# Attention with fused routing: the value product placed behind the next scores, and VectorE's finishing of a head one step later

## The diff under test

In a step of the attention TensorE does scores of block n + 3, then the value product of block n - 3, then the turn of block n. Before it did scores of block n + 3, the turn of block n, the value product of block n - 2. Written out as one stream, the value product of a block and the scores that followed it have changed places; the turns stand where they stood. VectorE finishes the second head of a pair in step 4 of the next pair and not 3, and the first head in step 7 and not 6. In step 7 the block has the order: row minimum of block 0 of the next pair, copy of turned block 7, finish; the row minimum of block 1 of the next pair follows in step 8. Three value products and not two are left behind the last pair.

```diff
@@ VectorE, pair @@
-                    if n == 3 and not first:
+                    if n == 4 and not first:
                         finish(i - 1, 1)
-                    if n == 6:
+                    if n == 7:
                         finish(i, 0)
@@ TensorE, pair @@
                         scores(i, r, n + 3)
                     elif not last:
                         scores(i + 1, 1 - r, n + 3 - STEPS)
+                    if n >= 3:
+                        value_product(i, n - 3)
+                    elif not first:
+                        value_product(i - 1, n - 3 + STEPS)
                     transposes(i, r, n, logits=not last)
-                    if n >= 2:
-                        value_product(i, n - 2)
-                    elif not first:
-                        value_product(i - 1, n - 2 + STEPS)
...
             pair(NP - 1, 1, last=True)
-            for n in range(STEPS - 2, STEPS):
+            for n in range(STEPS - 3, STEPS):
                 value_product(NP - 1, n)
```

## The computation

```python
scores = scale * np.matmul(q, k.transpose(0, 1, 3, 2))
cum = np.cumsum(np.log(np.clip(f, 0.0001, 1.0)), axis=-1)
decay = cum[:, :, :, None] - cum[:, :, None, :]
scores = np.where(causal, -1000000000.0, scores + decay)
scores = scores - np.max(scores, axis=-1, keepdims=True)
attn = np.exp(scores)
attn = attn / (np.sum(attn, axis=-1, keepdims=True) + 1e-09)
x = np.matmul(attn, v)                      # then (tokens, 512)
# experts: argmax of normalised logits; gate * (relu(x @ w1[e]) @ w2[e])
# output:  maximum(x @ w1, x @ w2, x @ w3) @ w_out
```

## The kernel as it stood

| | |
|---|---|
| time, median of 3 runs | 876.9 us (876.85 to 878.28) |
| the profiled execution's own time | 877.21 us |
| its span in the profile | 875.5 us |
| mean granted clock of TensorE | 0.988 |
| PE busy (matmul) | 838.3 us, 96% |
| DVE busy (VectorE) | 420.1 us, 48% |
| ACT busy (ScalarE) | 353.0 us, 40% |
| POOL busy (GpSimd) | 263.5 us, 30% |
| PE's share of the chain that ended last | 95% |

### Profiler output for the unedited kernel

The page is one execution under the profiler, slowest core; times in us unless marked ns, Lnnn a source line. Parts: engine busy times, 40 slices in busy tenths (PEclk is TensorE's granted clock), DMA queues, the critical chain, the costliest instruction groups (busy, mean ns, idle before and its releaser), DMA issues.

```text
span 875.5 us, 16605 instructions
## 1 busy us (share of the span) xinstructions
PE 838.3 (96%) x4967; PEld 762.8 (87%) x4968; DVE 420.1 (48%) x931; ACT 353.0 (40%) x684; POOL 263.5 (30%) x271
## 2 busy tenths in 40 slices
PE   4999999999669999999999999899999999999998
PEld 3999999999558888888888888699999999999996
DVE  5677778778885835629874000155131312213121
ACT  4666666676763443334343443233211212121111
POOL 3333333445245645445655433301010100000000
PEclk9999999999879999999999999999999999999999
DMA  6755556874555635436665110333010100010001
GB/s 160 205 141 143 132 132 174 254 212 105 153 194 179 223 100 193 126 137 215 209 195 182 38 48 25 110 99 106 37 37 36 36 14 25 1 37 1 37 1 37
DMA packets 53126, 98.16 MB, mean 112 GB/s; under 512 B 23704, under 2 KB 27160, under 8 KB 53088
## 3 DMA queue, kind: packets, MB, share of 16 engines
q1 hardware_dynamic: 46192, 80.09, 31.5%
q0 software_dynamic: 3440, 11.27, 4.4%
q10 hardware_dynamic: 3456, 6.29, 1.9%
HBM read 79.67 MB, written 17.97 MB: 112 GB/s over the span
## 4 chain that ended last, share of the span: by engine, by line
PE 95%; ACT 2%; DVE 2%; DMA 1%; issue 1%; POOL 0%; ACTq 0%; DVEq 0%
PE m_psH L1425 16%; PE m_psY L1425 16%; PE o_psU L1675 9%; PE o_psU L1677 9%; PE o_psU L1676 9%; PE psO L883 7%; PE psT L861 5%; PE psS L838 3%; PE o_psD L1677 3%; PE o_psD L1676 3%; PE o_psD L1675 3%; PE psS L839 2%; PE psO L878 2%; PE m_psT L1452 2%; PE psT L893 2%; PE m_psX L1415 1%
## 5 line engine op out<-in xcount | busy, mean ns | idle before, releaser
L1425 PE MATMUL m_psH<-wexp,m_x_high 128*128 x400 | 103.8, 402 | 1.9 <-ACT m_x_high L1363 1.9
L729 ACT ACTIVATE prob<-negs,rowmin 128x128 f32<-128x128 f32 (+2 forms) x144 | 83.4, 580 | 40.8 <-DVE rowmin L558 23.4
L1425 PE MATMUL m_psY<-wexp,m_h_high 128*128 x400 | 97.9, 397 | 1.2 <-ACT m_h_high L1374 1.2
L1675 PE MATMUL o_psU<-x_high,wb_high 128*128 128x384 f32 x288 | 97.5, 339 | 0.0
L1322 POOL TENSOR_TENSOR m_h_low<-hT,m_h_high 128x512 fp32r<-128x512 f32 x48 | 75.9, 1602 | 71.7 <-ACT hT L1375 71.7
L1677 PE MATMUL o_psU<-x_high,wb_low 128*128 128x384 f32 x288 | 96.3, 334 | 0.0
L1676 PE MATMUL o_psU<-x_low,wb_high 128*128 128x384 f32 x288 | 96.2, 334 | 0.0
L974 DVE TENSOR_TENSOR wexp<-raw,wexp 128x1024 fp32r<-128x1024 f32 x60 | 94.7, 1582 | 1.9
L1425 PEld LDWEIGHTS m_psH<-wexp,m_x_high 128*128 128x128 f32 x400 | 74.3, 191 | 17.5 <-issue 2.5
L1425 PEld LDWEIGHTS m_psY<-wexp,m_h_high 128*128 128x128 f32 x400 | 73.4, 188 | 16.1 <-issue 1.4
L1261 DVE CAST wexp<-raw 128x1024 fp32r<-128x1024 f32 x56 | 53.8, 961 | 69.0 <-PE m_psY L1425 69.0
(11 more groups left out here) (195 smaller groups left out, 1779.2 us busy)
## 6 DMA issues: line engine op xcount, KB each, us to landing
raw<-in_w SPq DMA_DIRECT2D x64, 512.0 KB, 4.8
qk_raw<-in_qk SPq DMA_DIRECT2D x64, 288.0 KB, 4.3
ys_dram<-y ACTq DMA_DIRECT2D x24, 256.0 KB, 2.0
vT_sb<-in_vT SPq DMA_DIRECT2D x16, 288.0 KB, 3.8
raw<-in_wf SPq DMA_DIRECT2D x6, 768.0 KB, 4.4
v_sb<-in_v SPq DMA_DIRECT2D x32, 128.0 KB, 2.6
out_rows_dram<-out_rows SPq DMA_DIRECT2D x16, 256.0 KB, 2.0
x_dram<-xall SPq DMA_DIRECT2D x3, 768.0 KB, 5.6
```

The costliest lines, as they stand in the source:

```text
L729: nc.scalar.activation(prob[b][:, 0:keys_of[b]], negs[b][:, :], ACT.Exp, bias=rowmin[b][:, :], scale=-1.0).then_inc(exp_done, 1)
L1425: return nc.tensor.matmul(out, rows[:, c, :], cols, start=start, stop=stop)
L1675: nc.tensor.matmul(out, ah, bh, start=(c == 0), stop=False)
```

## Measured

The kernel now needs 0.62% more time.

The changed kernel is slower. In eight executions of each it took 884.13 us (median; 882.31 to 887.17) and the kernel before 878.66 us (876.08 to 885.11); the ratio is 1.0062 with a 95% interval of 1.0036 to 1.0088, some 5.4 us. The profiled execution took 882.31 us with a span of 880.6 us, against 875.5 us before: 5.1 us more.

What follows compares the result with a forecast made beforehand. The prediction took TensorE to bound the attention and the change to add one wait of 0.48 us at each of 15 passages, 7.2 us on 876.9 us; it forecast 884.0 us, between 878.0 and 887.5.

Steps and rivals of the forecast that it cites:

- What bounds the attention: In the attention: TensorE bounds it, busy in all 40.00 us of the stretch, with VectorE at 30.78.
- Where the wait arises: Ahead of the scores of block 4, on block 1's row minimum, behind copy and first head's finish: about 0.48 us.
- How long VectorE takes: VectorE from 163.33: copy 0.47, finish 1.39, row minimum 0.42, so 165.61, with signals 165.7.
- The way to no slowdown: VectorE's copy and finish half a microsecond sooner, the finish's inner wait closing up: 876.9 us; chance within 0.2% 0.18.
- the new order can only leave the time alone or add waits: TensorE's order in the attention: no matmul is taken away and no wait was there to shorten, so no gain.
- is paid anew at each of the 15 passages: From each pair to the next, TensorE's wait recurs: 15 x 0.48 = 7.2 us.
- The finish of the second head has time: Moved ahead of the row minimum of block 7, which has time; no added wait named.
- The end of the attention: The tail of the attention has its last instructions in the same order, so it adds nothing.

## Review

### Why the prediction was right in the time and wrong in two of its steps

The changed kernel was forecast at 884.0 us, 7.1 us above 876.9; it took 884.13 us, 5.4 us more than the kernel before in eight executions of each (878.66 us, ratio 1.0062). The main cause is a wait of TensorE on VectorE at twelve of the fifteen passages from one pair of heads to the next: TensorE's scores of block 4 need VectorE's row minimum of block 1, and VectorE's finish of the first head now stands ahead of it. With the new order of TensorE kept and that finish moved behind the row minimum, a pair took 12.89 us; with the finish ahead of it, as in the changed kernel, 13.56 us. That is 0.67 us a pair for the wait. The new order gives back 0.33 us (12.89 against 13.22 in the kernel before), which leaves 0.34 us a pair.

In the two traces the twelve passages with this wait took 210.43 - 47.55 = 162.88 us, and the same twelve 158.84 us in the kernel before: 4.0 us. The second passage took 13.92 us and not 13.23, with a wait of 0.62 us on a load, and the first and the last cancel out (0.11 us more, 0.13 less). Together, from the first to the last scores of block 4, the traces differ by 204.84 - 200.13 = 4.7 us; behind that the attention ends 0.4 us later still, and the spans differ by 5.1 us.

- *What bounds the attention.* TensorE does: it was busy in all 40.00 us of a middle stretch before, and 38.72 of 40 after. Moving the finishes alone, in the old order, changed nothing (ratio 0.9995). Right.
- *Where the wait arises.* It was forecast ahead of the scores of block 4, on the row minimum of block 1, behind the copy of turned block 7 and the finish of the first head. The trace of the changed kernel has it there, 0.43 us long, on a row minimum. It takes the new order of TensorE: with VectorE's later finishes alone, the row minimum came out at 152.43 for scores that stood behind a value product until 152.57.
- *How long VectorE takes.* From the start of the turn of block 7 to the row minimum 162.84 to 165.61 = 2.77 us was forecast; 139.63 to 142.44 = 2.81 us was measured, and 0.06 us more until TensorE started, where 0.05 had been put in. The way to no slowdown that was named, that the wait inside the finish closes up, did not come: it was 0.43 us before and after. VectorE works in the order written: the row minimum of block 1, whose scores were started at 138.06, stood behind the finish. The Trainium skill, page "TensorE: Matmul & The Clock Gate", section "Architectural detail: the array is 16× 32×32, not 1× 128×128", says that VectorE's queue is strictly first in, first out; the trace agrees, with the row minimum of block 1 starting at 142.01, right behind the finish.
- *The step that failed: "the new order can only leave the time alone or add waits".* It also saves work time of TensorE. With the waits gone a pair took 12.89 us and not 13.22. So TensorE reached the scores of block 4 earlier than forecast, 125.54 to 127.74 = 2.20 us behind the start of the turn of block 7 and not 165.22 - 162.84 = 2.38, and the wait was worth 0.67 us and not 0.48. The profile's 0.43 us of idle time hides part of it, for the end of the matmul before is modelled; from start to start, the scores of block 4 came 0.70 us behind the turn of block 0, and 0.03 us where nothing stood in their way. The same saving over the whole pair was then worth 0.33 us.
- *The other step that failed: the wait "is paid anew at each of the 15 passages".* It was paid at twelve. At the second passage a load ended the wait, at the first TensorE had waited already ahead of the scores that open the pair (0.65 us, for a load), and at the last there was none. The forecast's term was 15 x 0.48 = 7.2 us; in its place stand 4.0 us at the twelve passages and 0.7 us at the second.
- *How close the time came.* That 884.13 us was measured for 884.0 is luck: the slowdown was 5.4 us and not 7.1, and the kernel before took 878.66 us as the median of eight executions, 1.8 us more than the 876.9 us of the first three from which the forecast was counted.
- *The finish of the second head has time.* Right: with this finish alone put back to where it was, the period stayed at 13.57 us.
- *The end of the attention.* Right as to order. From the last scores of block 4 to the end of the last value product it was 12.3 us before and 12.7 us after, a difference of 0.4 us that was not traced further.
- *What was not seen: the start.* Before, the value product of block 3 (about 1 us) covered PE ahead of the scores that open the second pair, which wait for VectorE and for a load. In the new order it comes behind them. In the changed kernel's trace the passage cost only 0.11 us more (14.97 for 14.86). In the three variants with the new order and its finish of the first head in step 6 or 8, PE waited 1.2 to 1.6 us there and ran at half the clock for nearly 7 us after it, and the passage took 18.0 to 18.3 us. That is much of why the new order with a period of 12.89 us is no faster as a whole (ratio 1.0013, interval 0.9983 to 1.0044). In its one trace the first passage took 18.04 us, the second 13.60 and three near 190 us 13.38, 13.15 and 14.64, the last with a wait of 1.10 us whose cause stays open; from the first to the last scores of block 4 it took 201.73 us, where the kernel before took 200.13. Whether an earlier load and an earlier row minimum in the first pair would mend that was not tried.
- *What stays open.* With the order alone (both heads finished where they were) a pair took 13.33 us, 0.44 more than with the first head's finish behind the row minimum of block 1. So the finish ahead of both row minima, of block 0 and of block 1, costs too, but how is not shown. The scores began 0.34 to 0.44 us after the second was out, where they began 0.06 us after it in the changed kernel, so something else ended this gap. It was not a late turn of block 0: that began 2.18 us behind the turn of block 7, and 2.17 in the changed kernel. And the new order's saving of 0.33 us a pair is measured, not explained.

### What to carry to other kernels

Moving a consumer earlier moves its waits earlier too: list what each moved instruction waits for, and where the other engine stands in its own order at that time. Two moves can meet: the later finishes were free alone (ratio 0.9995), until the new order took away the cover (a value product, 0.58 us from its start to that of the scores) that had hidden the other. And where the busiest engine gains from an order, ask of the idler engines that nothing without a deadline stands ahead of something with one; with the finish behind the row minimum the period in the middle of the attention was 12.89 us.

### What the runs showed of the hardware

The order of same matmuls changes their time. A turn of four blocks and a value product over two blocks (four records each) took 150.52 to 151.32 = 0.80 us in the old order (turn first):

```profile
150.52 0.60 PE L861 MATMUL psT<-ident,prob 128*128 128x128 f32 x4
150.96 0.56 PE L883 MATMUL psO<-v_sb,pT 128*128 128x73 f32 x4
151.32 0.48 PE L838 MATMUL psS<-kh,qs 128*128 128x512 f32 x1
...
151.88 0.27 PE L861 MATMUL psT<-ident,prob 128*128 128x128 f32 x1
151.99 0.79 PE L883 MATMUL psO<-v_sb,pT 128*128 128x73 f32 x6
152.57 0.38 PE L830 MATMUL psS<-kh,qs 128*128 128x288 f32 x1
```

and 119.48 to 120.24 = 0.76 us in the new one, in the kernel that has no wait left:

```profile
119.48 0.56 PE L883 MATMUL psO<-v_sb,pT 128*128 128x73 f32 x4
119.88 0.60 PE L861 MATMUL psT<-ident,prob 128*128 128x128 f32 x4
120.24 0.48 PE L838 MATMUL psS<-kh,qs 128*128 128x512 f32 x1
```

If each of the nine steps saves these 0.04 us, that is 0.36 us, near the measured 0.33. The gain stands at the turn: from the start of a turn of one block to the next matmul it took 0.11 us where a value product followed (151.88 to 151.99), and 0.03 us where scores followed (127.71 to 127.74 in the kernel that has no wait left). The value product gives a little of it back: the turn behind one of four records started 0.40 us after it (119.48 to 119.88), scores 0.36 us (150.96 to 151.32).

Neither kind is paced by its moving columns: a value product with 73 columns comes at the pace of a turn with 128, about 0.11 us each (eight records take 0.85 us from their start to that of the next matmul, or 0.106 us each). The Trainium skill, page "TensorE: Matmul & The Clock Gate", section "LDWEIGHTS (loading the stationary operand)", gives the columns divided by 1.2 as nanoseconds for a load of weights, 107 ns for 128 columns. The pace of 0.106 us agrees with that; no run here loads fewer columns, so that the loads set the pace is not shown.

How long TensorE waited did not settle alone whether its granted clock fell from 1.00 to 0.50 (from 2.4 to 1.2 GHz). At the first passage it did not fall after waits of 0.65 us (the changed kernel) and 1.16 us (the changed kernel with the second head's finish put back), and fell after 1.22, 1.24 and 1.60 us in the three variants with the first head's finish in step 6 or 8. Between 189 and 196 us it stayed at 1.00 after waits of 1.10, 1.27 and 1.47 us, and fell after 1.82, 1.95 and 2.50 us. From 30 to 35 us PE was fully busy at the half clock with 23 matmul records, where the kernel before had 42 in the same 5 us, so a reader who looks at busy shares alone doesn't see the time lost.
